# A hash product moved into the ring of score banks, and its neighbours moved with it

**Profile.** The page is one execution under the profiler, slowest core; times in us unless marked ns, Lnnn a source line. Parts: engine busy times, 40 slices in busy tenths (PEclk is TensorE's granted clock), DMA queues, the critical chain, the costliest instruction groups (busy, mean ns, idle before and its releaser), DMA issues.

```text
span 800.5 us, 10771 instructions
## 1 busy us (share of the span) xinstructions
PE 774.4 (97%) x3744; PEld 650.4 (81%) x3744; DVE 359.5 (45%) x524; ACT 437.4 (55%) x795; POOL 396.8 (50%) x359
## 2 busy tenths in 40 slices
PE   3899999999999999999999999999999999999997
PEld 2899888898998877788888888888888888888886
DVE  2688888888887333342322423232222322232222
ACT  2578888888888444444444544454444444444443
POOL 3224665665655667644454443544534445444451
PEclk9899999999999999999999999999999999999999
DMA  6656768778864263333333333333233432342321
GB/s 166 149 125 154 180 153 183 184 157 188 191 162 104 67 161 93 89 86 102 106 88 96 97 90 105 92 93 104 83 103 93 144 106 84 100 148 90 105 67 53
DMA packets 50485, 94.86 MB, mean 119 GB/s; under 512 B 11136, under 2 KB 13184, under 8 KB 50432
## 3 DMA queue, kind: packets, MB, share of 16 engines
q1 hardware_dynamic: 50432, 94.18, 45.2%
HBM read 66.06 MB, written 3.24 MB: 87 GB/s over the span
## 4 chain that ended last, share of the span: by engine, by line
PE 89%; POOL 4%; issue 2%; DVE 2%; ACT 2%; DMA 1%; SPq 1%; ACTq 0%; POOLq 0%; DVEq 0%
PE ring L778 32%; PE out_acc L761 9%; PE ring L802 8%; PE trans L802 8%; PE trans L742 8%; PE ring L800 7%; PE trans L800 7%; PE ring L730 4%; PE ring L731 4%; PE out_acc L717 3%; POOL wi_lo L370 1%; POOL wo_lo L375 1%; DMA y_qk<-lo 1%; POOL lo L311 1%; DVE neg_max L604 0%
## 5 line engine op out<-in xcount | busy, mean ns | idle before, releaser
L375 POOL TENSOR_TENSOR wo_lo<-w_raw,wo_hi 128x512 fp32r<-128x512 f32 x96 | 123.8, 1289 | 268.3 <-ACT wo_hi L516 268.3
L778 PE MATMUL ring<-x_hi,wi_hi 128*128 128x512 f32 x384 | 152.2, 396 | 1.3 <-POOL wi_lo L370 0.9
L778 PE MATMUL ring<-x_lo,wi_hi 128*128 128x512 f32 x384 | 151.3, 394 | 0.0
L778 PE MATMUL ring<-x_hi,wi_lo 128*128 128x512 f32 x384 | 151.3, 394 | 0.0
L523 ACT ACTIVATE act_raw<-ring 128x512 f32<-128x512 f32 x96 | 57.4, 598 | 147.3 <-PE ring L778 147.3
L370 POOL TENSOR_TENSOR wi_lo<-w_raw,wi_hi 128x512 fp32r<-128x512 f32 x96 | 127.3, 1326 | 0.5 <-ACT wi_hi L510 0.5
L475 ACT ACTIVATE probs<-ring,neg_max 128x768 f32<-128x768 f32 x96 | 86.6, 902 | 50.2 <-DVE neg_max L604 48.7
L604 DVE TENSOR_REDUCE neg_max<-ring 128x1 f32<-128x768 f32 x96 | 91.3, 951 | 41.4 <-PE ring L731 41.3
L668 DVE SCALAR_TENSOR_TENSOR act_raw<-act_raw,ring 128x512 f32<-128x512 f32 x48 | 33.0, 688 | 161.1 <-ACT act_raw L523 161.1
L665 DVE SCALAR_TENSOR_TENSOR act_raw<-act_raw,s_col 128x512 f32<-128x512 f32 x48 | 41.5, 865 | 141.1 <-ACT act_raw L523 141.1
L614 DVE TENSOR_TENSOR pt_lo<-trans,pt_hi 128x512 fp32r<-128x512 f32 x144 | 93.8, 680 | 3.0 <-ACT pt_hi L483 2.9
(11 more groups left out here) (85 smaller groups left out, 1324.2 us busy)
## 6 DMA issues: line engine op xcount, KB each, us to landing
w_raw<-in_w_in SPq DMA_DIRECT2D x96, 256.0 KB, 2.8
w_raw<-in_w_out SPq DMA_DIRECT2D x96, 256.0 KB, 2.6
raw<-in_qk SPq DMA_DIRECT2D x16, 384.0 KB, 3.4
x_qk<-hi SPq DMA_DIRECT2D x32, 192.0 KB, 4.3
y_qk<-hi SPq DMA_DIRECT2D x32, 192.0 KB, 4.7
y_qk<-lo SPq DMA_DIRECT2D x32, 192.0 KB, 5.2
inv_rows<-inv_dram SPq DMA_DIRECT2D x16, 384.0 KB, 5.3
v_raw<-in_v SPq DMA_DIRECT2D x16, 192.0 KB, 4.0
```

The costliest lines, as they stand in the source:

```text
L375: g.tensor_tensor(wo_lo[u % 2][:], w_raw[:, (2 * u + 1) % RW], words(wo_hi[u % 2][:]), ALU.subtract).then_inc(wo_lo_done, 1)
L778: m = mm(hid[u % 2], a[u % 2][:, w], c[:, x], start=n == 0, stop=n == 3 * KT - 1)
```

**Old kernel.**

| what | before |
|---|---|
| time, median of 3 runs | 801.51 us (800.86 to 802.66) |
| the profiled execution: its time, its span | 802.33 us, 800.5 us |
| PE busy, share of the span | 774.4 us, 97% |
| ACT busy | 437.4 us, 55% |
| POOL busy | 396.8 us, 50% |
| DVE busy | 359.5 us, 45% |
| from 140 to 180 us (attention): PE, DVE, ACT, POOL busy | 39.59, 33.52, 32.83, 26.71 us of 40 |
| from 30 to 45 us: PE busy, granted clock | 13.79 us of 15, 0.77 of full |
| from 400 to 800 us (nets): PE, DVE, ACT, POOL busy | 396.13, 110.23, 177.19, 178.85 us of 400 |

**Computes.**

```python
# attention over 2 batches x 8 heads, 768 positions, head size 64
q_bits = (einsum('bhsd,dk->bhsk', q, proj) > 0)        # 6 hash bits for each query
k_bits = (einsum('bhsd,dk->bhsk', k, proj) > 0)        # and for each key
mask = q_bucket[..., :, None] == k_bucket[..., None, :]
scores = where(mask, (q @ k.T) / 8, -1e9)
attn = softmax(scores)                                 # max, exp, sum
x = (attn @ v) -> (1536, 512)
# two nets, each 512 -> 2048 -> 512
x = (s * relu(x @ w_in1) ** 2 + b) @ w_out1
h = x @ w_in2
return (h * clip(h + 3, 0, 6) / 6) @ w_out2
```

**Change tried.** The hash of a head becomes one step: both halves are written to one pair of `ring` banks, one `tensor_scalar` of 768 columns reads them, and the pair is a place in the ring's order, behind the sixth unit of head h for the hash of head h+2 (the first two hashes stand at the start and behind the third unit). `ring_free` waits for whatever held the pair before: a unit's exponential or a hash's reading. `out_acc` is left to the value products alone, and both of their halves are read by ScalarE. GpSimd takes the rounding of q, k and v to the high part from ScalarE, in the third and sixth unit of a head. Buffers are also declared in another order.

```diff
+RING = ring_order()      # hash 0, units 0-2, hash 1, units 3-5, hash 2, units 6-11, hash 3, ...
         def scores_at(u):
-            return ring[u % 2][:, :, 0:HALF]
+            return ring[UNIT_PLACE[u] % 2][:, :, 0:HALF]
+        def hash_at(h):
+            return ring[HASH_PLACE[h] % 2][:, :, 0:HALF]
# TensorE
+            def ring_free(k):
+                if k >= 2:
+                    u, h = RING[k - 2]
+                    if h is None:
+                        pe.wait_ge(exp_done, u + 1)
+                    else:
+                        pe.wait_ge(bits_done, h + 1)
-            def hash_products(h, c):
+            def hash_products(h):
                 pe.wait_ge(lo_done, h + 1)
-                if h or c:
-                    pe.wait_ge(bits_done, 2 * h + c)
-                if c == 0 and h >= 3:
-                    pe.wait_ge(c1_read, h - 2)
+                ring_free(HASH_PLACE[h])
+                for c in range(2):
...
             def scores(u):
-                if u >= 2:
-                    pe.wait_ge(exp_done, u - 1)
+                ring_free(UNIT_PLACE[u])
             def value_products(h, part):
-                        pe.wait_ge(bits_done, 2 * min(h + 3, NH))
             for i in range(NU + QT):
                 if t == 5 and h + 2 < NH:
-                    hash_products(h + 2, 0)
-                if t == 0 and h and h + 1 < NH:
-                    hash_products(h + 1, 1)
+                    hash_products(h + 2)
# VectorE
-            def hash_bits(h, c):
+            def hash_bits(h):
+                vec.tensor_scalar(halves(bits[:]), hash_at(h)[0:ZR], threshold[:], weight[:], ALU.is_gt, ALU.mult
+                                  ).then_inc(bits_done, 1)
             for i in range(NU + LAG + 1):
                 if t == 0 and h and h + 1 < NH:
-                    hash_bits(h + 1, 0)
-                if t == 1 and h and h + 1 < NH:
-                    hash_bits(h + 1, 1)
-                if t == 5 and h:
-                    read_second_half(h - 1)
+                    hash_bits(h + 1)
# ScalarE
             for i in range(NU + LAG):
                 if t == 3 and h:
-                    read_first_half(h - 1)
+                    read_products(h - 1, 0)
+                if t == 5 and h:
+                    read_products(h - 1, 1)
-                if t == (3 if h else 4) and h + 2 < NH:
-                    split_high(h + 2)
-                if t == 4:
-                    values_high(h)
-                if t == 4 and h % 2 == 0 and 4 <= h:
+                if t == 5 and h % 2 == 0 and 4 <= h:
                     x_high((h - 4) // 2)
# GpSimd
             for i in range(NU):
-                if t == 2 and h % 2 == 0 and h >= 4:
+                if t == 2 and h + 2 < NH:
+                    split_high(h + 2)     # g.tensor_copy
+                    split_low(h + 2)
+                if t == 3 and h % 2 == 0 and h >= 4:
                     add_mean(pair)
-                if t == 4 and h + 2 < NH:
-                    split_low(h + 2)
                 if t == 5:
+                    values_high(h)        # g.tensor_copy
                     values_low(h)
```

More of the change, by code:

```diff
@@ L62, in last_group, with ring_order @@
     return h * GROUPS + (QT * t + QT - 1) // 4
+def ring_order():
+    order = [(None, 0)]
+    for u in range(NU):
+        order.append((u, None))
+        if u == 2:
+            order.append((None, 1))
+        if u % QT == QT - 1 and u // QT + 2 < NH:
+            order.append((None, u // QT + 2))
+    return order
+RING = ring_order()
+UNIT_PLACE = {u: k for k, (u, _) in enumerate(RING) if u is not None}
+HASH_PLACE = {h: k for k, (_, h) in enumerate(RING) if h is not None}
 def build(nc, qk, v, proj, w_in1, w_out1, w_in2, w_out2, s, b, out):
@@ L85, in build @@
         x_lo = sb("x_lo", [P, KT * TOK], F32R)
+        w_raw = sb("w_raw", [P, RW, 512])
+        wi_hi, wi_lo = sbs(2, "wi_hi", [P, KT * P], F32R), sbs(2, "wi_lo", [P, KT * P], F32R)
+        wo_hi, wo_lo = sbs(2, "wo_hi", [P, DM], F32R), sbs(2, "wo_lo", [P, DM], F32R)
+        act_raw = sbs(2, "act_raw", [P, BLK])
+        act_hi, act_lo = sbs(2, "act_hi", [P, BLK], F32R), sbs(2, "act_lo", [P, BLK], F32R)
         raw = sbs(2, "raw", [P, SEQ])
@@ L96, in build @@
         probs = [probs_all[:, i * SEQ:(i + 1) * SEQ] for i in range(NP)]
+        ident = sb("ident", [P, P])
         pt_hi = sb("pt_hi", [P, QT * QT, BW], F32R)
@@ L108, in build @@
         inv = sb("inv", [P, NH, 2, QT])
-        ident = sb("ident", [P, P])
         q_scale = sb("q_scale", [P, 1])
@@ L114, in build @@
         weight = sb("weight", [ZR, 1])
[L116 to L120, removed]
         s_col, b_col = sb("s_col", [P, 1]), sb("b_col", [P, 1])
@@ L212, in place_bits @@
                 x, placed, rows = x_qk[h % 2], bits_placed[h % 2], slice(HD, XR)
-                sp.wait_ge(bits_done, 2 * h + 2)
+                sp.wait_ge(bits_done, h + 1)
                 sp.dma_start(words(x[rows, 0]), words(bits[0:2 * BITS])).then_inc(placed, 16)
@@ L304, in scale_queries, with split_high @@
                                 ).then_inc(scaled, 1)
+            def split_high(h):
+                pool.wait_ge(scaled, h + 1)
+                if h:
+                    pool.wait_ge(parts_placed[(h - 1) % 2], ((h - 1) // 2 + 1) * 96)
+                    pool.wait_ge(z_ready, h)
+                    pool.wait_ge(lo_done, h)
+                g.tensor_copy(hi[:], raw[h % 2][:]).then_inc(hi_done, 1)
             def split_low(h):
@@ L309, in split_low, with values_high @@
                     pool.wait_ge(parts_placed[(h - 1) % 2], ((h - 1) // 2 + 1) * 96)
-                    pool.wait_ge(z_ready, 2 * h)
+                    pool.wait_ge(z_ready, h)
                 g.tensor_tensor(lo[:], raw[h % 2][:], words(hi[:]), ALU.subtract).then_inc(lo_done, 1)
+            def values_high(h):
+                pool.wait_ge(v_loaded[h % 2], h // 2 * 16 + 16)
+                if h >= 2:
+                    pool.wait_ge(pv_ready, 2 * h - 2)
+                g.tensor_copy(v_two[h % 2][:, :, own(h)], v_raw[h % 2][:]).then_inc(v_hi_done, 1)
             def values_low(h):
@@ L396, in _ @@
             scale_queries(0)
+            split_high(0)
             split_low(0)
@@ L400, in _ @@
             scale_queries(1)
+            split_high(1)
             split_low(1)
@@ L460, in _ @@
             sc = nc.scalar
[L462 to L468, removed]
             def exponential(u):
@@ L483, in turned_high, with read_products @@
                 sc.activation(pt_hi[:, *blocks(n)], turned_at(n), ACT.Copy).then_inc(pt_hi_done, 1)
[L485 to L492, removed]
+            def read_products(h, c):
+                act.wait_ge(pv_ready, 2 * h + c + 1)
                 if h % 2 == 0 and h >= 4:
@@ L497, in read_first_half @@
                     act.wait_ge(odd_moved, (h // 2) * 16)
-                sc.activation(home(h)[:, 0:OW // 2], out_acc[:, 0:OW // 2], ACT.Copy).then_inc(c0_read, 1)
+                sc.activation(home(h)[:, c * (OW // 2):(c + 1) * (OW // 2)], out_acc[:, 0:OW // 2], ACT.Copy
+                              ).then_inc((c0_read, c1_read)[c], 1)
             def x_high(pair):
@@ L548, in read_acc @@
                         sc.activation(result[:, m], acc[m][:], ACT.Copy).then_inc(copied_act, 1)
-            split_high(0)
-            split_high(1)
             for i in range(NU + LAG):
@@ L574, in _ @@
             hidden(0)
-            read_first_half(NH - 1)
+            read_products(NH - 1, 0)
             wo_high(1)
+            read_products(NH - 1, 1)
             for u in range(1, NUNIT):
@@ L593, in _ @@
             vec = nc.vector
-            def hash_bits(h, c):
-                dve.wait_ge(z_ready, 2 * h + c + 1)
+            def hash_bits(h):
+                dve.wait_ge(z_ready, h + 1)
                 if h:
                     dve.wait_ge(bits_placed[(h - 1) % 2], ((h - 1) // 2 + 1) * 32)
-                vec.tensor_scalar(bits[:, c * HALF:(c + 1) * HALF], out_acc[0:ZR, 0:HALF], threshold[:], weight[:],
-                                  ALU.is_gt, ALU.mult).then_inc(bits_done, 1)
+                vec.tensor_scalar(halves(bits[:]), hash_at(h)[0:ZR], threshold[:], weight[:], ALU.is_gt, ALU.mult
+                                  ).then_inc(bits_done, 1)
             def row_max(u):
@@ L615, in turned_low @@
                                   ).then_inc(pt_lo_done, 1)
[L617 to L624, removed]
             vec.memset(q_scale[0:HD], SCALE).then_inc(cols_done, 1)
@@ L638, in _ @@
             dve.wait_ge(consts_done, 9)
-            hash_bits(0, 0)
-            hash_bits(0, 1)
+            hash_bits(0)
             for i in range(NU + LAG + 1):
                 h, t = divmod(i, QT)
-                if i in (3, 4):
-                    hash_bits(1, i - 3)
+                if i == 3:
+                    hash_bits(1)
                 if t == 0 and h and h + 1 < NH:
-                    hash_bits(h + 1, 0)
```

(35 more changed lines are left out.)

**After the run.** The kernel needs nearly the same time, 0.47% more.

| what | before | after |
|---|---|---|
| time, median of 20 runs | 801.61 us (799.65 to 803.17) | 805.24 us (799.77 to 810.13) |
| ratio after to before, 95% interval | | 1.0047 (1.0031 to 1.0063) |
| span of the profiled execution | 800.5 us | 806.0 us |
| start of the scores of the attention's last unit, in the trace | 252.18 us | 266.85 us |
| one unit of the nets (24 products), 500 to 511 us | 5.54 us | 5.44 us |

The kernel became slower by 0.47%, and its times spread over 10 us where they spread over 3.5. But the fourth row and the last show two much larger movements under the small one: the attention's last unit starts 14.7 us later, and the nets then take 9.2 us less than before (14.7 - 5.5).

A forecast was written before the change was run, and what follows sets the result against it. No engine was held full; the time lay where the loop of TensorE, VectorE and ScalarE waits at the change of head. 801.5 + 5.5 - 3.5 = 803.5 us, range 793 to 811 us, chance of slower 0.51.

The forecast's parts named there:

- The mechanism at the change of head: Attention, change of head: next head's first scores wait for the sixth unit's exponential, no longer the fifth's, about 1 us later.
- the gain at the start: Start: third head's earlier rounding removes a 2.28 us remainder wait, first hash read once saves about 1 us; 3.5 us gained.
- The steps that were priced: Changes of head and start of the attention: 5.5 us lost at the former, 3.5 us gained at the latter.
- the nets stay the same: Nets: no change in their time was expected, so they add nothing to the sum.
- The loss at the change of head: Attention, 14 changes of head: value products 0.6 us later, 0.2 us given back, 0.4 us each, 5 to 6 us lost.
- The opposite outcome: Attention: relieved VectorE and ScalarE shorten every loop, a head gains 0.5 us; 791 us with the start; chance of faster 0.37.

The follow-up runs named there:

- the hash in the ring alone: Kernel before with only the hash changed: one ring pair behind the sixth unit, read in one operation, no wait of the value products for it; 808.38 us.

**Why the prediction was right, and what it had not seen.**

The forecast was 803.5 us, slower: 5.5 us lost at the changes of head, 3.5 us won at the start and nothing in the nets. Measured were 805.24 us. The mechanism at the change of head and the gain at the start were right, but that the sum came so near is luck. Two terms that the forecast left at nothing, 11.8 us lost and 8.4 us won, nearly cancel; their difference of 3.4 us is almost the whole measured loss of 3.6 us (805.24 - 801.61). The steps that were priced come to a loss of about 0.4 us in the traces and 0.7 by medians (793.43 + 8.4 - 801.13), where the forecast had 2.0; so most of the slowdown came from what it had not seen.

- **The main cause of the measured outcome** is a step that the forecast never priced: GpSimd adds a pair's mean behind the rounding and the remainder of a later head instead of ahead of them, and the mean ends some 3 us later in its head (13.13 us after the head's first scores in place of 10.03). The DMA queue issues in order and waits for that mean. The transfers that need it, the loads behind them and the placing of the next head's operands then move in one burst, the last part of the placing takes up to 10.4 us to land, where it took at most 6.1 with the mean ahead, and the next rounding, its hash and with it every second head come late, by up to 4.2 us. With the mean alone put ahead again the changed kernel took 793.43 us. With the mean left late, but the transfers that wait for it issued behind the placing, it took 793.35 us, against 805.24; there the placing was issued about as late (17.8 to 20.5 us after an even head's first scores, against 18.9 to 20.1) but landed within 6.3 us, so most of the cost is the crowding. In the traces, from the first scores of the third head to those of the last, the mean's place is worth 14.2 us (209.0 against 194.8). The diff showed the line that moved; to price it, one had to ask who waits for it, and which transfers that wait would push together.
- **The step that failed outright** was that the nets stay the same. The order in which buffers are declared had been passed over, yet it moves the nets' operands to other addresses, and their 96 units went from 5.54 to 5.44 us. One unused buffer of 448 bytes per partition in the kernel before, and nothing else, gave 792.76 us against 801.13: about 8.4 us.
- **The loss at the change of head** was forecast as the next head's first scores 1 us later, since they now wait for the exponential of the sixth unit, value products 0.6 us later, 0.2 us given back in the rest of the head, 0.4 us in sum. Heads of the changed kernel that no late transfer disturbs show 0.91 us, 0.39 us and nothing given back, in sum 0.4 us: 15.10 against 14.70. The mechanism was right: with the hash in the ring alone the first scores of a head follow that exponential, and a head took 15.41 us. The turns in front of the value products came 0.76 us later (the forecast had 0.9 for the remainders that they wait for), and taking away the value products' own wait for the hash gave back 0.37 us of it. The rest of the change gives back 0.31 us per head (15.41 to 15.10), but in that very chain and not in the rest of the head: VectorE no longer reads the second half of the value products ahead of the sixth unit's maximum. The forecast counted 14 changes; two fall into the start, and at the last distance, where no hash stands, the kernel wins 0.55 us (14.08 to 13.53).
- **The gain at the start** was forecast as 3.5 us, 2.28 for the wait for the third head's remainder and about 1 for the first hash, read in one operation. In the traces the third head's first scores start 3.35 us earlier, at 45.16 in place of 48.51, and the wait is gone. With the hash in the ring alone, which keeps the wait, they start 1.02 us earlier, at 47.49; the other 2.33 us come with the rest of the change.
- **The opposite outcome**, in which the relieved engines absorb the later scores and shorten every loop, did not come: from the third head on no distance between heads was under 15.06 us in any kernel with the hash in the ring, except the last, where no hash stands at the change.

The terms close on the traces: -3.35 us to the third head's first scores, +17.8 from there to the last head's (14.2 of them the mean's place, 3.6 the ring), +0.2 within the last head, -9.2 in the nets: +5.5 us, the difference of the two spans. The 3.6 us of the ring are small because the traced execution of the kernel before had one head of 15.60 us that is not repeated in the trace with the pad. The traced execution of the changed kernel lay above the median of its runs; by medians the mean's place is worth 11.8 us (805.24 - 793.43). The wide spread of the changed kernel went with the late mean: in four runs each, the two kernels without its cost lay within 0.6 us, 793.0 to 793.6. Why single runs differ was not traced.

Not tried: which remainders are good (only 192 and 128 on division by 512 were compared); the two gains, mean first and addresses, on the kernel before's own hash; and the parts of the relief one by one, so that the 0.31 us are read off the timelines and not shown by a run of their own.

**What to carry to other kernels.**

When a diff moves an operation within an engine's program, look up every wait for it, and above all whether one sits in a DMA queue ahead of transfers that have nothing to do with it: in one queue a mean that ended 3 us later in its head pushed transfers together that had left apart, and cost 4.2 us of that head. A line that only reorders declarations moves addresses, and can be worth more than the change itself: here 8.4 us against a net change of 3.6. A resource that is handed round in a ring has no free place: whoever joins must be priced along the chain that now closes through the ring, here sixth scores, maximum, exponential, first scores.

**What the runs showed of the hardware that was not expected.**

The same matmuls ran at another rate when nothing but the addresses of the nets' buffers in SBUF, the core's on-chip memory, had changed. With the nets' buffers at remainder 192, the `L778` products of 512 columns start 0.23 us apart, twelve in 2.80 us; with them at 128, twelve take 2.72 us. The weights loads beside them take 0.187 us in both kernels, so their own shown length does not tell. The pad moves all buffers of the nets at once, so which of them matters, and by what mechanism, was not isolated.

Waits cost more than they last where TensorE's clock falls in them. The changed kernel, 173 to 176 us:

```profile
173.00:176.00 3.00, 1.01 (x3) 1.02 (x4) 0.00 (x0) 0.69 (x2) 2.84 (x4) 0.68 0.10 17
```

TensorE did nothing for 3.42 us up to 174.99, and head 10's first scores came 4.21 us later than undisturbed (7.25 against 3.04); the granted clock of the window is 0.68 of 2.4 GHz on average, between the levels of 1.2 and 2.4 GHz, and the products of 384 columns that follow start 0.32 us apart instead of 0.18. In head 5 the granted clock stayed at 1.00 (105 to 109 us), and there a wait of 2.19 us made the first scores 2.06 us late (5.10 against 3.04). The Trainium skill, "TensorE: Matmul & The Clock Gate", What's actually happening, says that the throttled state is the default and that activity releases it; the trace agrees, with the two distances above.
